# Keys by row of the first four pairs: loaded, or turned from keys by feature

**Profile.** One profiled execution on the slowest core, in us unless ns is written; L12 is line 12 of the kernel. 1 busy time (PEld: TensorE's weight loads), 2 busy tenths in 40 slices (PEclk: granted clock), 3 DMA queues, 4 the chain that ended last, 5 costly groups with the idle time before them and its releaser, 6 DMA issues.

```text
span 986.2 us, 15625 instructions
## 1 busy us (share of the span) xinstructions
PE 966.8 (98%) x6004; PEld 892.3 (90%) x6004; DVE 505.3 (51%) x1332; ACT 326.4 (33%) x561; POOL 179.8 (18%) x162
## 2 busy tenths in 40 slices
PE   6999999999999999999999999999999999999996
PEld 5999989999999998998998989899898989898995
DVE  4456340419629639639634586637272735536320
ACT  1332431521431431431334353334242424333320
POOL 3775400021030020020020410121201021111102
PEclk9999999999999999999999999999999999999998
DMA  9999690196486470370347378374626446351403
GB/s 326 331 329 344 246 412 17 44 394 173 153 287 200 135 293 8 131 279 27 128 144 254 94 119 237 106 214 93 187 42 164 113 118 160 107 138 23 117 11 42
DMA packets 88895, 166.14 MB, mean 168 GB/s; under 512 B 13104, under 2 KB 50224, under 8 KB 82432
## 3 DMA queue, kind: packets, MB, share of 16 engines
q1 hardware_dynamic: 70816, 124.76, 38.8%
q0 software_dynamic: 10896, 28.95, 12.7%
q10 hardware_dynamic: 7120, 11.57, 3.3%
HBM read 128.19 MB, written 49.75 MB: 180 GB/s over the span
## 4 chain that ended last, share of the span: by engine, by line
PE 95%; DMA 2%; SPq 1%; issue 0%; POOL 0%; POOLq 0%; ACT 0%; ACTq 0%
PE bank L574 30%; PE bank L575 30%; PE bank L576 30%; PE bank L636 1%; PE bank L625 1%; PE bank L587 1%; DMA result<-y_out,idx 1%; PE bank L610 1%; DMA q_decay_sb<-q_decay 1%; DMA qk_in<-kT 1%; PE bank L585 1%; PE bank L659 0%; PE bank L651 0%; PE bank L629 0%; SPq L406 0%
## 5 line engine op out<-in xcount | busy, mean ns | idle before, releaser
L574 PE MATMUL bank<-x_hi,wb_sb 128*128 128x384 f32 x432 | 145.4, 336 | 0.0
L576 PE MATMUL bank<-x_hi,wb_sb 128*128 128x384 f32 x432 | 144.4, 334 | 0.0
L575 PE MATMUL bank<-x_lo,wb_sb 128*128 128x384 f32 x432 | 144.3, 334 | 0.0
L1608 POOL DMA_INDIRECT result<-y_out,idx x40 | 65.1, 1628 | 355.4 <-ACT y_out L1033 231.9
L1582 POOL DMA_INDIRECT rows_scratch<-yt,slot_i x36 | 38.3, 1064 | 367.6 <-DVE slot_i L1261 256.8
L1136 DVE TENSOR_TENSOR h_raw<-bank,sig 128x384 f32<-128x384 f32 x64 | 35.6, 556 | 121.4 <-PE bank L576 120.9
L574 PE MATMUL bank<-xa_hi,w_hi 128*128 128x384 f32 x256 | 85.9, 335 | 0.0
L576 PE MATMUL bank<-xa_hi,w_lo 128*128 128x384 f32 x256 | 85.6, 335 | 0.0
L575 PE MATMUL bank<-xa_lo,w_hi 128*128 128x384 f32 x256 | 85.6, 334 | 0.0
L574 PE MATMUL bank<-wo_hi,h_hi 128*128 128x512 f32 x216 | 85.0, 394 | 0.0
L576 PE MATMUL bank<-wo_hi,h_lo 128*128 128x512 f32 x216 | 84.2, 390 | 0.0
(11 more groups left out here) (171 smaller groups left out, 2175.7 us busy)
## 6 DMA issues: line engine op xcount, KB each, us to landing
wb_sb<-w_split SPq DMA_DIRECT2D x32, 1024.0 KB, 4.9
w_in<-w SPq DMA_DIRECT2D x8, 2048.0 KB, 10.1
w_raw<-w SPq DMA_DIRECT2D x32, 512.0 KB, 7.1
w_split<-wb_sb SPq DMA_DIRECT2D x8, 1024.0 KB, 16.8
rows_scratch<-pads ACTq DMA_DIRECT2D x8, 774.0 KB, 7.0
xa_in<-rows_scratch SPq DMA_DIRECT2D x32, 192.0 KB, 5.7
result<-zeros POOLq DMA_DIRECT2D x1, 4864.0 KB, 23.4
qk_in<-qT SPq DMA_DIRECT2D x16, 288.0 KB, 4.6
```

What stands on the lines that cost most here:

```text
L574: pe.matmul(o, a_hi, b_hi, start=first, stop=False)
L575: pe.matmul(o, a_hi, b_lo, start=False, stop=False)
L576: return pe.matmul(o, a_lo, b_hi, start=False, stop=last)
L1608: pool.indirect_dma_start(out, bass.IndirectOffsetOnAxis(ap=idx[0:p, n:n + 1], axis=0), y_out[n % 3][0:p, :], None, compute_op=ALU.add,).t ...
```

**Starting point.**

- time, median of three: 988.81 us
- the profiled execution's own time: 988.0 us
- its span: 986.2 us
- TensorE busy: 966.8 us (98%)
- VectorE, ScalarE, GpSimd busy: 505.3, 326.4, 179.8 us
- share of TensorE in the chain that ended last: 95%
- DMA in the first three of 40 slices: 326, 331, 329 GB/s
- TensorE busy, 0 to 5, 5 to 10, 10 to 15 us: 0.00, 3.42, 4.61 us
- TensorE busy, 15 to 20, 20 to 25, 25 to 30 us: 4.00, 3.22, 5.00 us
- TensorE busy, 30 to 35, 35 to 40, 40 to 60 us: 4.14, 5.00, 20.00 us

**Task.**

```python
def _attn_ref(q, k, v):
    scale = 1.0 / np.sqrt(D_)
    scores = scale * np.matmul(q, k.transpose(0, 1, 3, 2))
    gamma = 1.0 - 2.0 ** (-5.0 - np.arange(H, dtype=np.float32))
    rel = pos[:, None] - pos[None, :]
    Dmat = np.where(rel >= 0, gamma[:, None, None] ** rel[None, :, :], 0.0)
    return np.matmul(scores * Dmat[None, :, :, :], v)

def _moe_ref(x, w_gate, w_val, w_out):
    gate = 1.0 / (1.0 + np.exp(-(x @ w_gate)))
    return gate * (x @ w_val) @ w_out
```

**Patch.** Rows of keys of units 0 to 3 are no longer loaded. TensorE turns the keys by feature of such a unit with four transposes into bank 0 or 2, and ScalarE copies them, one copy for each head with the decay as its scale, to where the load put them. For this the identity comes in a load of its own ahead of the decays. GpSimd scales keys of units 4 to 15 alone. For the first units TensorE's order is scores of u+1, transposes of u+1, outputs of u, states of u+1; from unit 4 on it is the former one. The eight semaphores of the prefill become one.

```diff
@@ block.sync, load_unit
-                sp.dma_start(kv_in[r][:, 0:NBLK, :], kn[b, hp]).then_inc(kv_dma[r], 16)
+                if u >= NP_:
+                    sp.dma_start(kv_in[r][:, 0:NBLK, :], kn[b, hp]).then_inc(kv_dma[r], 16)
@@ block.tensor
+            def turn_keys(u):
+                if u == 0:
+                    pe.wait_ge(const_in["ident"], 16)
+                if u >= 2:
+                    pe.wait_ge(keys_made, 2 * u - 2)
+                for c in range(NBLK):
+                    t = slice(P * c, P * c + P)
+                    mm = pe.transpose(KEYS[u % 2][:, t], qk_in[RING[u]][:, 1, t], cst[:, C_ID:C_ID + P])
+                mm.then_inc(keys_turned, 1)
+
             def states(u):
                 r = RING[u]
-                pe.wait_ge(kv_dma[r], 32 * TURN[u] + 32)
-                pe.wait_ge(k_decayed, u + 1)
+                pe.wait_ge(kv_dma[r], 32 * TURN[u] + 16)
+                if u < NP_:
+                    pe.wait_ge(keys_made, 2 * u + 2)
+                else:
+                    pe.wait_ge(k_decayed, u + 1 - NP_)
...
             scores(0)
+            turn_keys(0)
             pe.wait_ge(fill_set, 1)
             states(0)
             for u in range(UNITS):
                 if u + 1 < UNITS:
                     scores(u + 1)
+                if u + 1 < NP_:
+                    turn_keys(u + 1)
+                    back(u)
+                if u + 1 < UNITS:
                     states(u + 1)
-                back(u)
+                if u + 1 >= NP_:
+                    back(u)
@@ block.scalar
+            def keys_out(u):
+                if u == 0:
+                    act.wait_ge(const_in["k_decay"], 16)
+                act.wait_ge(keys_turned, u + 1)
+                for h in range(2):
+                    rows_ = slice(DH * h, DH * h + DH)
+                    act.activation(kv_in[RING[u]][:, 0:NBLK, rows_],
+                                   KEYS[u % 2][:, :].rearrange("p (c f) -> p c f", f=P)[:, :, rows_], ACT.Copy,
+                                   scale=k_decay_sb[:, 2 * u + h:2 * u + h + 1]).then_inc(keys_made, 1)
...
             act.dma_start(k_decay_sb[:, :], k_decay).then_inc(const_in["k_decay"], 16)
+            act.dma_start(cst[:, 0:C_TRI], consts[:, 0:C_TRI]).then_inc(const_in["ident"], 16)
             load_decay(0)
             act.dma_start(tail_decay_sb[:, :, :, :], tail_decay).then_inc(const_in["tail_decay"], 16)
-            act.dma_start(cst[:, :], consts[:, 0:C_IOTA]).then_inc(const_in["cst"], 16)
+            act.dma_start(cst[:, C_TRI:C_IOTA], consts[:, C_TRI:C_IOTA]).then_inc(const_in["cst"], 16)
             act.wait_ge(qk_dma[1], 32)
             load_decay(1)
             act.wait_ge(qk_dma[2], 32)
             load_decay(2)
             load_decay(3)
+            keys_out(0)
             for u in range(UNITS):
+                if u + 1 < NP_:
+                    keys_out(u + 1)
                 attention_out(u)
@@ block.gpsimd
-            decay_k(0)
             decay_q(0)
             for u in range(1, UNITS):
-                decay_k(u)
+                if u >= NP_:
+                    decay_k(u)
                 decay_q(u)
```

More of the change, by code:

```diff
@@ L223, in program @@
         q_decay_in = [sem(f"q_decay_in{i}") for i in range(NP_)]
-        const_in = {t: sem(f"{t}_in") for t in ("k_decay", "tail_decay", "cst")}
+        const_in = {t: sem(f"{t}_in") for t in ("k_decay", "tail_decay", "ident", "cst")}
         small_in = [sem(f"small_in{i}") for i in range(3)]
@@ L244, in program @@
         padded = sem("padded")
-        prefilled = [sem(f"prefilled{i}") for i in range(E)]
+        prefilled = sem("prefilled")
         xa_dma = [sem(f"xa_dma{i}") for i in range(2)]
@@ L253, in program @@
         k_decayed = sem("k_decayed")
+        keys_turned = sem("keys_turned")
+        keys_made = sem("keys_made")
         q_decayed = sem("q_decayed")
@@ L379, in program @@
         UNITS = B * NP_
+        KEYS = (bank[0], bank[2])
         RING = [0, 1, 2, 3] * 3 + [0, 1, 2, 0]
@@ L908, in prefill @@
                               pads.rearrange("p (a c) -> p a c", a=1).to_broadcast([P, TJ, ROW])
-                              ).then_inc(prefilled[e], 16)
+                              ).then_inc(prefilled, 16)
             def h_round(c, f):
@@ L1533, in decay_k @@
                 r, hp = RING[u], u % NP_
-                if u == 0:
+                if u == NP_:
                     pool.wait_ge(const_in["k_decay"], 16)
-                pool.wait_ge(kv_dma[r], 32 * TURN[u] + 32)
+                pool.wait_ge(kv_dma[r], 32 * TURN[u] + 16)
                 keys = kv_in[r][:, 0:NBLK, :].rearrange("p c (h f) -> p c h f", h=2)
@@ L1584, in scatter @@
                         ).then_inc(scattered[2 * j + k], 16)
-            for e in range(E):
-                pool.wait_ge(prefilled[e], 16)
+            pool.wait_ge(prefilled, 16 * E)
             scatter(0)
```

**Effect.** About level: a run takes 0.44% more time than it did.

The changed kernel takes 992.93 us (median of four runs, 992.23 to 994.32) against 988.81 before: 4.1 us more between the medians, and a ratio of 1.0044 with a 95% interval of 1.0032 to 1.0056. The span of the profiled execution grew from 986.2 to 990.4 us.

The account below looks back on a forecast made before the run. TensorE sets the end, so a shifted start is handed on nearly whole: unit 3 ends at about 36.8 us instead of 33.01, part absorbed by 0.86 idle, so 3 us more: 991.8 us, between 988.8 and 995.5.

Parts of the forecast that it names:

- the copies end at 16.3 us: Start, scalar queue: wait until 12.1, issuing to 14.3, table load to 15.6, then two key copies of unit 0.
- unit 0 ends near 22.3: Unit 0 on TensorE after the copies: states 1.12 us, scores of unit 1 2.4, four transposes 0.5, outputs 2.0.
- units 1 to 3 are a serial loop of 4.8 us each: Outputs precede the next states: states 0.69, VectorE chain 1.9, outputs 2.0, with handovers 4.8; unit 3 ends about 36.8.
- part of 0.86 us of idle time comes back: TensorE idled 0.86 us between 30 and 35 us; this can absorb part of the delay at unit 3's end.
- the other side: Table load and decay issues out of the way, unit 0's keys by 10 us: 986; faster by over 0.3%, chance 0.08.
- its two terms: Unit 0's keys waiting for the scalar queue (unit 0 ends near 22.3), then units 1 to 3 serial at 4.8 us.

**Why the prediction was right.**

- **The main cause.** The forecast was 991.8 us, and the time was 992.93. The loss of 4.1 us comes from the keys of the first unit being made late, in a kernel whose units 1 to 4 can't make up for it. Their copy stands on the scalar engine behind a wait that has nothing to do with them, the landing of unit 2's queries and keys (12.25 us), behind four decay issues (to 14.11) and the table load (14.20 to 15.48). The states of unit 0 then begin at 16.48 us instead of 9.07. With that one call moved ahead of the waits, and nothing else, the changed kernel took 987.91 us instead of 992.93, and unit 4 ended 5.93 us earlier, exactly as much as unit 0 did. The late start is needed for the loss, but alone it isn't all of it: put into the kernel before, it moved the end of unit 4 by 1.54 us of the 4.09. There units 1 to 4 then took 16.17 us, in the changed kernel 18.83.
- **Forecast: the copies end at 16.3 us, and the scalar queue is why.** They ended at 16.35 (15.50 + 0.85). The parts held too: the wait at 12.25 for a forecast of 12.1, the table load at 14.20 for 14.3. The two copies took 0.85 us where 0.7 was forecast and began 0.1 earlier than forecast, so that the sum came closer than its parts is luck. The Trainium skill, "DMA: Bandwidth & Descriptors", section "Anatomy of one DMA — SWDGE (gpsimd) path", says that a semaphore wait happens on the sequencer that issues, not in the DMA engine. The trace agrees for the scalar queue: the decay issue at 12.27 follows the landing at 12.25, and the copies, which needed only transposes that were through at 7.90, stood behind it.
- **Forecast: unit 0 ends near 22.3.** It ended at 22.97. The mis-sized terms were the transposes, put at 0.5 us and 0.77 in the chain, the outputs, put at 2.0 and 2.17 (20.80 to 22.97), and 0.18 until the states began. The states and the scores right after TensorE had stood still were priced well, 1.12 us for 1.12 and 2.43 for 2.4. The forecast called TensorE "cold" there, and as a clock that isn't shown: the profile has a granted clock of 1.00 from 15 to 20 us, though the same states took 1.12 us in unit 0 and 0.64 in unit 1.
- **Forecast: units 1 to 3 are a serial loop of 4.8 us each.** It was 4.96 (22.97, 27.93, 32.89, 37.85), and the loop is the one forecast: states 0.64, VectorE 1.92 (23.64 to 25.56), outputs. The mis-sized term was the outputs, 2.24 (25.69 to 27.93) for 2.0. That the loop left the transposes out was right: TensorE does those of units 2 and 3 while VectorE works. With the 0.67 of unit 0 this puts the end of unit 3 at 37.85 instead of the 36.8 that was forecast, and that is nearly all of the 1.1 us by which the time (991.8) was too low.
- **Forecast: part of 0.86 us of idle time comes back.** 0.75 did: unit 4 took 3.95 us (37.85 to 41.80) where it had taken 4.70 (33.01 to 37.71).
- **Forecast of the other side: keys of unit 0 by 10 us bring everything 3 us forward, 986.** With the first copies moved ahead the keys were there at 10.43 and unit 4 ended 1.84 us earlier than before, not 3; the median was 987.91 beside 988.65 for the kernel before, a ratio of 0.999 with 1.0 at the end of its interval. So the lever was the right one and its worth was put too high.
- **What the sum didn't say: how its two terms hang together.** It added the late start and the loop. The new order alone in the kernel before cost nothing (988.72). The late start alone in the kernel before cost only 1.3 us (989.93 against 988.65), though unit 0 ended 6.74 us later there: that kernel had 3.64 us of waits in units 1 to 4 anyway, most of them for loads of decays and keys, and the late start used up 3.33 of them. The changed kernel's units 1 to 4 wait for their own steps and for no load, and their 18.83 us stand whether they start early or late; so there the late start costs its full 5.93 us at the end of unit 4. With TensorE's former order and the transposes a unit ahead, and the late start kept, units 1 to 4 took 16.92 us, but unit 0 ended 0.93 us later and the time was still 991.76.
- **Where the megabyte went.** The 1 MB of keys that is no longer loaded did come free: the queue was empty by about 21 us. But the next load, that of unit 4, needs the buffer of unit 0 and was issued at 23.01 instead of 16.38 us, so that the DMA engines moved 79 GB/s between 20 and 25 us where they had moved 372. The late unit 0 turned the saving into a pause of the queue; with the first copies moved ahead that load was issued at 17.07 us, and they moved 369 GB/s in the same 5 us. No wait of TensorE in units 1 to 4 ended with a load of this queue, so the pause itself isn't shown to have cost time.

**What to carry to other kernels.**

The scalar engine here both issues loads and computes, and it held its computing back behind every wait that its issues have: when a step moves to such an engine, look at what stands ahead of its first instance in program order, not at how busy the engine is. A delay at the start costs what the waits behind it can't absorb: the same late first unit cost 1.3 us in a kernel that waited for loads afterwards and 4.9 us ((992.93 - 988.81) + (988.65 - 987.91), each beside its own measurement of the kernel before) in one whose units waited for their own steps and for no load. And a load that is saved at the start can bring later loads forward only if they can be issued; here the buffer of the next one was held by the very unit that came late, and it was issued 6.63 us later than before (23.01 against 16.38).

**What the runs showed that was not expected.**

The table load doesn't come as soon as the scalar engine is free. With the first copies moved ahead, that engine had nothing else to do while TensorE turned the keys, and still its table load began at 8.30 us, after the transposes (7.17 + 1.06 = 8.23), so its 1.28 us lie between them and the first copy. In the kernel before it began at 15.80, ahead of the outputs that its first copy needed (16.34), and with the late start alone in that kernel at 15.73, while the first copy began at 23.12. The program has two waits ahead of the first copy of the changed kernel (for the scale and for the transposes) and one ahead of that of the kernel before; whether that decides the place of the load wasn't tried.

The Trainium skill, "ScalarE: Activation LUTs", section "What ACT_TABLE_LOAD costs", gives about 1283 ns for the load and about 1380 ns of drain with it, 2.66 us in all for a switch to a different set. The load agrees (1.28 us in every run), but a drain behind it does not show here: the first copy starts at 9.59, and 8.30 + 1.28 is 9.58. Nor does one behind the next load of the changed kernel, at 42.99: its next instruction starts at 44.29.
